# The up products of an MLP in Strassen's scheme: seven block products in place of eight

## The diff under test

The second MLP works in 6 blocks of 768 tokens and 8 pairs of hidden tiles. For a pair, the 2 by 2 blocks of the weight (2 hidden tiles x 2 halves of the model dimension) times the 2 by 2 blocks of the tokens (2 halves of the model dimension x 2 halves of 384 tokens) are made of 7 products of sums of blocks. Each product is 6 matmuls of 384 columns; the 7 share two PSUM banks, and VectorE mixes them into the four blocks c of the hidden layer. One of the 7 products and one of the 6 down tiles (6 matmuls of 512 columns) of the pair before take turns on TensorE. The sums of weight blocks are made, split and stored to HBM in the first MLP, one pair in each batch (`Sevenfold`), and each pair's weights, 2.75 MB, are read back in each block (`PairWeights`). The sums of token blocks are made and split once a block (`BlockInput`), for the first block in the last half batch of the first MLP. The core of the diff (the lines of `sigmoid_mlp` that it takes out are not repeated):

```diff
-T = 512
+T = 768
...
+class Sevenfold:
...
+    def load(self, sp, m, first):
+        if not first:
+            sp.wait_ge(self.lo_done, self.PIECES * m)
+        sp.dma_start(self.s.stage[:, :, :], self.raw[bass.ds(4 * m, 4), :, :].rearrange("u p n -> p u n")).then_inc(self.raw_in, 16)
+    def store(self, sp, m, n):
+        at, w = self.place(n)
+        sp.wait_ge(self.lo_done, self.PIECES * m + n + 1)
+        sp.dma_start(self.out[m, :, at:at + 2 * w], self.s.ring[:, n % 2, 0:2 * w].bitcast(F32)).then_inc(self.stored[n % 2], 16)
...
+    def add(self, dve, m):
+        s, v, H = self.s, self.nc.vector, BANK // 2
+        a11, a12, a21, a22 = s.stage[:, 0, 0:H], s.stage[:, 0, H:], s.stage[:, 2, 0:H], s.stage[:, 2, H:]
+        s1, s2, s3, s4 = [s.sums[:, i, :] for i in range(4)]
+        dve.wait_ge(self.raw_in, 16 * m + 16)
+        v.tensor_tensor(s1, a21, a22, ALU.add).then_inc(self.summed, 1)
+        v.tensor_tensor(s3, a11, a21, ALU.subtract).then_inc(self.summed, 1)
+        dve.wait_ge(self.summed, 4 * m + 1)
+        v.tensor_tensor(s2, s1, a11, ALU.subtract).then_inc(self.summed, 1)
+        dve.wait_ge(self.summed, 4 * m + 3)
+        v.tensor_tensor(s4, a12, s2, ALU.subtract).then_inc(self.summed, 1)
+    def hi(self, act, m, n, first):
+        _, w = self.place(n)
+        act.wait_ge(self.raw_in, 16 * m + 16)
+        if n in self.SUM:
+            act.wait_ge(self.summed, 4 * m + self.SUM[n][1])
+        if not (first and n < 2):
+            act.wait_ge(self.stored[n % 2], 16 * (self.USES[n % 2] * m + n // 2))
+        self.nc.scalar.activation(self.s.ring[:, n % 2, 0:w], self.source(n), ACT.Copy).then_inc(self.hi_done, 1)
+    def lo(self, pool, m, n):
+        _, w = self.place(n)
+        pool.wait_ge(self.hi_done, self.PIECES * m + n + 1)
+        ring = self.s.ring[:, n % 2, :]
+        self.nc.gpsimd.tensor_tensor(ring[:, w:2 * w], self.source(n), ring[:, 0:w].bitcast(F32),
+                                     ALU.subtract).then_inc(self.lo_done, 1)
...
+class BlockInput:
+    ORDER = (0, 1, 5, 6, 2, 3, 4)
+    STEP = {5: 1, 2: 2, 3: 3, 4: 4}
...
+    def difference(self, dve, n, step):
+        v = self.nc.vector
+        if step == 1:
+            dve.wait_ge(self.x_in, 16 * n + 16)
+            op = v.tensor_tensor(self.ta, self.b12, self.b11, ALU.subtract)
+        elif step == 2:
+            dve.wait_ge(self.diff, 4 * n + 1)
+            op = v.tensor_tensor(self.tb, self.b22, self.ta, ALU.subtract)
+        elif step == 3:
+            dve.wait_ge(self.lo_done, 7 * n + 3)
+            op = v.tensor_tensor(self.ta, self.b22, self.b12, ALU.subtract)
+        else:
+            dve.wait_ge(self.lo_done, 7 * n + 5)
+            op = v.tensor_tensor(self.tb, self.tb, self.b21, ALU.subtract)
+        op.then_inc(self.diff, 1)
+    def source(self, j):
+        return {0: self.b11, 1: self.b21, 5: self.ta, 6: self.b22, 2: self.tb, 3: self.ta, 4: self.tb}[j]
+    def hi(self, act, n, turn, q):
+        j = self.ORDER[q]
+        act.wait_ge(self.x_in, 16 * n + 16)
+        if j in self.STEP:
+            act.wait_ge(self.diff, 4 * n + self.STEP[j])
+        self.nc.scalar.activation(self.x[turn][:, j, 0, :, :], self.source(j), ACT.Copy).then_inc(self.hi_done, 1)
+    def lo(self, pool, n, turn, q):
+        j = self.ORDER[q]
+        pool.wait_ge(self.hi_done, 7 * n + q + 1)
+        self.nc.gpsimd.tensor_tensor(self.x[turn][:, j, 1, :, :], self.source(j),
+                                     self.x[turn][:, j, 0, :, :].bitcast(F32), ALU.subtract).then_inc(self.lo_done, 1)
...
-    TOK2_AT = 6
+    DIFF_AT = {2: (1,), 3: (2,), 6: (3, 4)}
+    SPLIT_AT = {2: (0,), 3: (1, 2), 4: (3, 4), 7: (5, 6)}
...
             if not last:
                 sp.wait_ge(s.a_lo, NQ * i + NQ)
                 sp.dma_start(s.a_raw[:, h, :, :], aTd[b + 1, :, :, h * N:h * N + N]).then_inc(s.a_in[h], 16)
+            if has_pair(h, last):
+                if first:
+                    sp.wait_ge(rest_lo, F)
...
-            if last:
-                if h == 0:
-                    sp.wait_ge(rest_lo, F)
-                if h == 1:
-                    sp.wait_ge(s.y_stored, 32)
-                    tok2.load(sp, yT, 0)
-                for f in range(F):
-                    u = next_unit(h, f)
-                    if u is not None:
-                        if u >= 4:
-                            sp.wait_ge(next_lo, u - 3)
-                        sp.dma_start(stage[:, u % 4, :], w2_raw[u, :, :]).then_inc(next_in[u % 4], 16)
-                        if u == 3:
-                            store_y(sp, i - 1)
+            if has_pair(h, last):
+                for n in range(seven.PIECES):
+                    seven.store(sp, b, n)
+            if last and h == 1:
+                seven.all_stored(sp, B)
+                sp.wait_ge(s.y_stored, 48)
+                xin.load(sp, 0)
+                sp.wait_ge(gate_done, F * i + 9)
+                first_weights(sp)
...
-                if last and h == 1 and f == TOK2_AT:
-                    act.wait_ge(tok2.x_in, 16)
-                    tok2.split_hi(act, range(4))
-                if last and next_unit(h, f) is not None:
-                    u = next_unit(h, f)
-                    act.wait_ge(next_in[u % 4], 16 * (u // 4) + 16)
-                    nc.scalar.activation(W2.hi(u), stage[:, u % 4, :], ACT.Copy).then_inc(next_hi, 1)
+                if has_pair(h, last) and piece(f) is not None:
+                    seven.hi(act, b, piece(f), first)
+                if last and h == 1:
+                    for q in SPLIT_AT.get(f, ()):
+                        xin.hi(act, 0, 0, q)
...
+                if has_pair(h, last) and f == 1:
+                    seven.add(dve, b)
+                if last and h == 1:
+                    for step in DIFF_AT.get(f, ()):
+                        xin.difference(dve, 0, step)
...
+def sigmoid_mlp(nc, ctx, s, xin, W, left, out, ps):
+    NB, M, TT, H = NTOK // T, 8, T // P, T // 2
+    C11, C21, C22, C12 = range(4)
+    PART = {(0, 0): C11, (1, 0): C21, (1, 1): C22, (0, 1): C12}
+    DIFF_AT = {1: (1,), 2: (2,), 4: (3, 4)}
+    SPLIT_AT = {1: (0,), 2: (1, 2), 3: (3, 4), 5: (5, 6)}
...
+    def bank(pair, j):
+        return ps[:, 6 + (7 * pair + j) % 2, 0:H]
...
+        def block(i, turn, first, last):
+            for pair in range(M):
+                n = M * i + pair
+                if first and pair == 0:
+                    left.products_read(sp)
+                else:
+                    sp.wait_ge(prod, 7 * n)
+                if not (last and pair == M - 1):
+                    W.load_up(sp, (pair + 1) % M)
+                W.load_down(sp, pair)
+                if first and pair == 0:
+                    left.store(sp)
+                    sp.wait_ge(s.y_stored, 16 * (NTOK // s.HALF))
+                if not last and pair == 0:
+                    xin.all_split(sp, i)
+                    xin.load(sp, i + 1)
...
     def gpsimd(pool):
+        def lo(n, pair, k):
+            pool.wait_ge(h_hi, 4 * n + k + 1)
+            part = h_part[:, pair % 2, k, :, :]
+            nc.gpsimd.tensor_tensor(part[:, 1, :], c[:, k, :], part[:, 0, :].bitcast(F32), ALU.subtract).then_inc(h_lo, 1)
+        def block(i, turn, first, last):
+            for pair in range(M):
+                n = M * i + pair
+                split = [] if last else SPLIT_AT.get(pair, ())
+                if not (first and pair == 0):
+                    lo(n - 1, pair - 1, C12)
+                lo(n, pair, C11)
+                for q in split[0:1]:
+                    xin.lo(pool, i + 1, 1 - turn, q)
+                lo(n, pair, C21)
+                for q in split[1:2]:
+                    xin.lo(pool, i + 1, 1 - turn, q)
+                lo(n, pair, C22)
...
     def scalar(act):
+        def sigmoid(n, k, at):
+            act.wait_ge(mixed, 7 * n + at)
+            nc.scalar.activation(sig[:, k % 2, :], c[:, k, :], ACT.Sigmoid, scale=GELU_SLOPE).then_inc(sig_done, 1)
+        def hi(n, pair, k):
+            act.wait_ge(gated, 4 * n + k + 1)
+            nc.scalar.activation(h_part[:, pair % 2, k, 0, :], c[:, k, :], ACT.Copy).then_inc(h_hi, 1)
+        def copy(i, t):
+            act.wait_ge(t_done, TT * i + t + 1)
+            nc.scalar.activation(o_out[t], ps[:, t, :], ACT.Copy).then_inc(o_free[0], 1)
+        def block(i, turn, first, last):
+            for pair in range(M):
+                n = M * i + pair
+                split = [] if last else SPLIT_AT.get(pair, ())
+                copies = pair == 0 and not first
+                act.wait_ge(prod, 7 * n + 1)
+                nc.scalar.activation(u[:, 0, :], bank(pair, 0), ACT.Copy).then_inc(u1_done, 1)
+                if first and pair == 0:
                     left.copy_act(act)
+                else:
+                    hi(n - 1, pair - 1, C12)
+                if copies:
+                    act.wait_ge(s.y_stored, 16 * (NTOK // s.HALF))
```

(286 more changed lines are left out.)

165 lines of the change are left out of this document (36 added, 129 removed).

## What the kernel has to compute

```python
def _moe_ref(x, w_gate, w_val, w_out, rms_g):           # first MLP, its input is the attention's output
    rms = np.sqrt(np.mean(x * x, axis=-1, keepdims=True) + 1e-06)
    xn = x / rms * rms_g
    g = xn @ w_gate
    silu = g * (1.0 / (1.0 + np.exp(-g)))
    return (silu * (xn @ w_val) @ w_out).astype(np.float32)

def _moe2_ref(x, w_in, w_out):                          # second MLP
    h = x @ w_in                                        # the up products
    g = h * (1.0 / (1.0 + np.exp(-1.702 * h)))
    return (g @ w_out).astype(np.float32)               # the down products

def reference(...):
    x = attention(q, k, v, p)                           # 4608 tokens x 512
    return _moe2_ref(_moe_ref(x, ...), ...)             # d_ff 1536, then 2048
```

## The kernel as it stood

| | before |
|---|---|
| median of 3 runs | 1607.39 us (1606.76 to 1607.66) |
| profiled execution, its span | 1607.14 us, 1605.2 us |
| TensorE matmul busy | 1570.4 us (98%) |
| VectorE, ScalarE, GpSimd busy | 539.3, 592.0, 513.5 us (34, 37, 32%) |
| 1280 to 1360 us, in the second MLP: TensorE, VectorE, ScalarE, GpSimd busy | 79.91, 14.40, 20.96, 21.57 of 80 us |
| HBM read, written | 61.87, 24.64 MB |
| DMA rate in the first two fortieths of the span | 384, 401 GB/s |

### Its profile

One profiled execution on the slowest core, in us unless ns is written; L12 is line 12 of the kernel. 1 busy time (PEld: TensorE's weight loads), 2 busy tenths in 40 slices (PEclk: granted clock), 3 DMA queues, 4 the chain that ended last, 5 costly groups with the idle time before them and its releaser, 6 DMA issues.

```text
span 1605.2 us, 26447 instructions
## 1 busy us (share of the span) xinstructions
PE 1570.4 (98%) x10520; PEld 1329.2 (83%) x10520; DVE 539.3 (34%) x998; ACT 592.0 (37%) x1172; POOL 513.5 (32%) x517
## 2 busy tenths in 40 slices
PE   6879999999999999999999999999999999999999
PEld 4548898898989898988988888888888888888887
DVE  4874544444454545444411212121211212121211
ACT  4765444444444444445442322222222322222322
POOL 1336333233333233325464223222222222232221
PEclk9989999999999999999999999999999999999999
DMA  9972000000000000012230101000010101010000
GB/s 384 401 283 72 23 20 23 26 22 25 22 24 24 7 25 22 22 45 61 75 120 27 53 1 53 0 28 25 0 52 0 52 0 52 0 52 0 27 0 27
DMA packets 40754, 87.23 MB, mean 54 GB/s; under 512 B 3072, under 2 KB 20480, under 8 KB 36864
## 3 DMA queue, kind: packets, MB, share of 16 engines
q1 hardware_dynamic: 40704, 86.52, 15.1%
HBM read 61.87 MB, written 24.64 MB: 54 GB/s over the span
## 4 chain that ended last, share of the span: by engine, by line
PE 55%; issue 29%; POOL 10%; DVE 4%; ACT 2%; DMA 0%; POOLq 0%; SPq 0%; ACTq 0%
PE ps L1070 19%; PE ps L1083 18%; POOL h_part L1231 9%; PE ps L1317 5%; PE ps L1325 5%; PE ps L220 3%; PE ps L129 1%; POOL x_part L263 1%; DVE max L597 1%; PE ps L745 0%; PE ps L756 0%; PE ps L712 0%; DVE sum L635 0%; PE ps L686 0%; DVE a L627 0%
## 5 line engine op out<-in xcount | busy, mean ns | idle before, releaser
L1070 PEld LDWEIGHTS ps<-h_part,w_rest 128*128 128x128 f32 x2304 | 313.4, 188 | 51.8 <-issue 49.6
L1231 POOL TENSOR_TENSOR h_part<-hid,h_part 128x512 fp32r<-128x512 f32 x144 | 189.6, 1317 | 520.8 <-ACT h_part L1254 520.8
L1083 PE MATMUL ps<-a_part,m_part 128*128 128x288 f32 x2304 | 338.4, 296 | 8.1 <-DVE hid L1037 5.1
L1070 PE MATMUL ps<-h_part,w_rest 128*128 128x288 f32 x2304 | 345.6, 299 | 0.0
L1083 PEld LDWEIGHTS ps<-a_part,m_part 128*128 128x128 f32 x2304 | 315.8, 189 | 13.1 <-DVE hid L1037 7.6
L1285 DVE TENSOR_TENSOR hid<-hid,ps 128x512 f32<-128x512 f32 x144 | 99.1, 688 | 615.9 <-ACT hid L1248 615.9
L952 POOL TENSOR_TENSOR h_part<-hid,h_part 128x288 fp32r<-128x288 f32 x192 | 158.3, 824 | 435.7 <-ACT h_part L992 435.7
L1248 ACT ACTIVATE hid<-ps 128x512 f32<-128x512 f32 x144 | 86.5, 600 | 419.1 <-PE ps L1317 419.1
L1037 DVE TENSOR_TENSOR hid<-hid,ps 128x288 f32<-128x288 f32 x192 | 86.6, 451 | 291.3 <-ACT hid L990 291.0
L992 ACT ACTIVATE h_part<-hid 128x288 fp32r<-128x288 f32 x192 | 85.7, 446 | 209.9 <-DVE hid L1040 209.9
L1325 PE MATMUL ps<-w_third,h_part 128*128 128x512 f32 x648 | 155.1, 391 | 0.8
(11 more groups left out here) (93 smaller groups left out, 1214.5 us busy)
## 6 DMA issues: line engine op xcount, KB each, us to landing
k<-kT SPq DMA_DIRECT2D x8, 1152.0 KB, 11.0
q<-qT SPq DMA_DIRECT2D x8, 1152.0 KB, 11.3
yT<-y_out SPq DMA_DIRECT2D x16, 576.0 KB, 3.1
x_raw<-yT SPq DMA_DIRECT2D x9, 1024.0 KB, 6.8
v<-v SPq DMA_DIRECT2D x8, 1024.0 KB, 11.8
stage<-w SPq DMA_DIRECT2D x32, 256.0 KB, 3.2
out<-o_out SPq DMA_DIRECT2D x8, 1024.0 KB, 5.0
w_gv<-w_gv SPq DMA_DIRECT2D x6, 1024.0 KB, 13.1
```

The source lines that it names most:

```text
L1070: last = nc.tensor.matmul(y_ps[:, k, 0:N], w_rest[:, f, at:at + P], h_part[:, f % R, h, 0:N], start=(f == 0 and j == 0), stop=(f == F - 1 ...
L1083: last = nc.tensor.matmul(bank, s.m_part[:, c, w, Q, at:at + P], s.a_part[:, h, a, Q, 0:N], start=(Q == 0 and j == 0), stop=(Q == NQ - 1 a ...
L1231: nc.gpsimd.tensor_tensor(h_part[:, f % R, 1, :], hid[:, f % R, :], h_part[:, f % R, 0, :].bitcast(F32), ALU.subtract).then_inc(h_lo, 1)
```

## Expected

The prediction took TensorE to bound the second MLP and summed 1607.4 - 35 (products) + 12 (first down tile waits) + 6 (transition) + 2 (first pair) = 1592 us, range 1576 to 1610.

## Measured

New time over old: 0.9852, so faster.

| | before | after |
|---|---|---|
| median | 1607.36 us (1606.76 to 1607.66, 4 runs) | 1583.54 us (1582.76 to 1584.03, 4 runs) |
| ratio, 95% interval | | 0.9852, 0.9835 to 0.9869 |
| profiled span | 1605.2 us | 1581.6 us |
| first up product of the second MLP starts at | 812.03 us | 819.29 us |
| from there to the end | 793.2 us | 762.3 us |

The kernel is 1.5% faster. In the traces the second MLP takes 30.9 us less, and it starts 7.3 us later.

What follows compares the result with a forecast made beforehand.

Steps and rivals of the forecast that it cites:

- The gain of the products: Second MLP on TensorE: 1728 up matmuls of 227 ns (392 us) become 2016 of 177 ns (357 us), 35 us less.
- The wait for the first down tile: Each pair's first down tile waits for c21's low part: 0.2 to 0.3 us in each of 48 pairs, 12 us.
- The transition: Last half batch of the first MLP: loading the first block's tokens, with ScalarE asking early, costs some 6 us more.
- The down tiles: Second MLP on TensorE: the change leaves the 1728 down matmuls alone, so no cost was set for them.
- The first pair: Start of the second MLP: without down tiles to cover its mixes, this pair adds 2 us.
- these sums: Sums of weights, made in the first MLP: they fall in engines with room, so no cost was set.
- The way to the other side: Mixes and c21 chain cost 1 us a pair, VectorE and GpSimd slowing each other: about 1628 us; slower overall had 0.18.

## Review

### Why the prediction was right, and where its terms were off

**The main cause.** The forecast said that TensorE bounds the second MLP and that the gain is an eighth of the up columns, less what shorter matmuls cost more per column. That is what happened. Twelve matmuls of 512 columns took 2.72 us before, 226.7 ns each; a product of six matmuls of 384 columns takes 1.045 us, 174 ns each. So 144 such groups of twelve, 391.7 us, became 336 products, 351.1 us: 40.6 us less. With the seventh product made twice, so that a pair again has eight, and all the rest of the change kept, the kernel took 1629.1 us, against 1607.0 us before and 1583.5 us with seven. Leaving the eighth product out is worth 45.6 us; the rest of the change costs 22 us, and 24 us are left as the gain. That the whole came within 9 us of the forecast is luck in part: two terms that were too pessimistic, by 5.6 and some 10 us, and two costs that it put at nothing, of 8.6 and 2 us, went opposite ways.

**The gain of the products was undersized.** The forecast took 177 ns for a 384-column matmul, and so a gain of 35 us where 40.6 were measured. It drew a straight line through 141 ns for 288 columns, read from one group that stood behind eight small matmuls of another shape. Undisturbed groups of the same shape took 1.58 us for twelve, 131.7 ns; a line from there gives 172 ns and a gain of 44 us, so that the line itself is off by 2 ns too.

**The wait for the first down tile was oversized.** That tile needs the low part of the hidden block c21, whose gate stands on VectorE behind the two mixes of product 5. The forecast held the first down tile of each pair back by 0.2 to 0.3 us, 12 us in all, because two mixes, a gate, a copy and a subtraction, with 0.5 us for handovers and the like, come to 3.7 us, and a down tile and two products cover 3.5. The chain took 3.34 us, under the 3.48 us that cover it. The lengths of the steps were right (0.55, 0.53 and 1.02 us); the sum was not: VectorE's operations begin 0.47 us apart and overlap, and the handovers took 0.3 us. The first tile and the product behind it take 2.48 us where the others take 2.43, so some 0.05 us a pair is left; the tile's weight load, which waits for the low part, starts 0.08 us ahead of its matmul where the next tile's starts 0.18 us ahead. With two down tiles in front of the point where the low part is needed, 1.39 us more room in each pair, the kernel took 1580.1 us, 3.4 us less (3.5 us in the second MLP of the traces); that bounds what this wait and its likes cost.

**The transition was right in place, and in size by luck.** The forecast set 6 us for ScalarE's wait on the first block's tokens, in line ahead of a sigmoid, at the passage from the first MLP to the second. The trace shows 4.0 us of gap on TensorE and 2.6 us more while the granted clock was at 0.50. Asking for the tokens three hidden tiles later removed both, and the kernel took 1578.5 us, 5.1 us less. The forecast had only the gap in mind, 2 us less than it set; the slow matmuls behind it were not foreseen, nor the 1.3 us that the kernel before waited at its own passage and that went away. The Trainium skill, in "TensorE: Matmul & The Clock Gate", section "What's actually happening", names two states of the array clock, 1.2 and 2.4 GHz, by how busy the engine has lately been; the trace agrees, 254 ns a matmul (791.43 to 794.48 us, twelve) against 131.7 ns.

**The down tiles were not left alone.** The forecast counted their 1728 matmuls as unchanged. A tile of six takes 1.39 us where half of a group of twelve took 1.36: some 8.6 us over 288 tiles. Down matmuls as such are not slower: at the end of the kernel, where six tiles stand in a row with no product between, they start 227 ns apart from the second tile on. The slow ones are the first behind a change from 384 to 512 columns. With tiles made two at a time, so half as many changes, the first nine of twelve started 231 ns apart and the last three 227, and two tiles and two products took 4.87 us, as much as before that edit: each change then cost about twice as much. It is not the reading of weights: from 1560 to 1568 us, where the trace shows the DMA engines idle, tiles still took 1.39 us. Why a change slows the matmuls behind it stays open.

**The other terms.** The first pair, with no down tiles to cover its mixes, waited 1.2 us (2 were forecast); the down tiles of the last pair waited 0.9 us; the first MLP, with the sums of weights in it, grew by 2 us beside the transition. The forecast put these sums at nothing, in engines with room; but 1.4 us are one wait of TensorE, at 168.68 us, for an output copy on VectorE, which stood behind the first pair's sums and their wait for a load. The kernel before lost some 3.3 us within its own second MLP (789.8 us from its first up product to its last matmul, for 786.5 us of matmuls at their pace), mostly some 0.37 us at the start of each later block, which went away. Together: -40.6 + 8.6 + 5.3 (6.6 us of transition, less 1.3 us that the kernel before waited there) + 2.0 + 2.4 of waits in the other pairs, c21's above all, + 2.1 - 3.3 = -23.5 us, against 23.6 us between the two spans.

**The way to the other side did not open.** The forecast's rival, 1628 us, had VectorE and GpSimd slow each other in the mixes and the c21 chain, by 1 us a pair. They do slow each other: the gates, with both operands in SBUF, took 693 ns on average where 550 ns is their length alone. But the mixes, with one operand in PSUM, did not slow: the 69 that began inside a GpSimd operation, with at least 0.3 us of it to come, took 0.55 to 0.56 us. And of the gates only the one on c21 stands in the tight chain; GpSimd was idle there, and that gate took 0.55 us in each of the 48 pairs.

### What to carry to other kernels

On a kernel that TensorE fills, leaving out one block product of eight pays its time on TensorE (45.6 us here), as long as the vector engines' extra work fits into the time of the products around it; but shorter matmuls and the rest of such a scheme take some back (22 us here). Put enough other matmuls between a product and the use of its mixed result: here a down tile and two products, 3.48 us, for a chain of 3.34 us. Read the pace of a shape from several undisturbed groups in a row, not from one behind another shape. Put the request for a transfer at a place in an engine's program where the data has landed: a wait there holds up all that the engine does next, and TensorE may come back from the gap at half its clock, as it did here.

### What the runs showed of the hardware

At a granted clock of 1.00, float32r matmuls of 288, 384 and 512 columns, each with a weight load of its own, start 131.7, 174 and 227 ns apart. The Trainium skill's "TensorE: Matmul & The Clock Gate", section "Back-to-back issue gap", gives N / 2.4 + 2.5 ns for an isolated warm matmul, and says that streams with weight loads differ; here the rows decide. They lie 12 to 14 ns above its N / 2.4 (120, 160 and 213 ns), as an estimate.

VectorE and GpSimd in the kernel after, at three times; in the first two all operands lie in SBUF, in the third the mix on VectorE reads one from PSUM:

```profile
789.75 0.96 DVE L353 TENSOR_TENSOR ta<-x_raw 128x768 f32<-128x768 f32 x1 [6.30 <-DMA x_raw<-yT]
...
790.67 1.81 POOL L380 TENSOR_TENSOR x<-x_raw,x 128x768 fp32r<-128x768 f32 x1 [5.86 <-ACT x L375]
```

```profile
1217.01 1.85 POOL L380 TENSOR_TENSOR x<-x_raw,x 128x768 fp32r<-128x768 f32 x1
...
1217.28 2.40 DVE L353 TENSOR_TENSOR ta<-x_raw 128x768 f32<-128x768 f32 x1
```

```profile
1255.17 1.02 POOL L1360 TENSOR_TENSOR h_part<-c,h_part 128x384 fp32r<-128x384 f32 x1 [4.94 <-ACT h_part L1389]
...
1255.48 0.56 DVE L1442 TENSOR_TENSOR c<-u,ps 128x384 f32<-128x384 f32 x1 [0.94 <-PE ps L1518]
```

The same subtraction on VectorE took 0.96 us with GpSimd idle for all but its last 0.04 us, and 2.40 us when it began during one of GpSimd's: it then ended 0.82 us after GpSimd's end (1219.68 and 1218.86 us), nearly its own full length. The Trainium skill's "Trainium Architecture — The Big Picture", section "What this means for kernel authors", says that the two engines contend for a shared port pair, and that it is an exclusive lock and not a split of bandwidth; these rows agree. The mix, inside a GpSimd subtraction, kept its length.
